# The first stage's gate and value products as seven block products of sums, on pairs of 384-token tiles

## The diff under test

The first stage now runs pair by pair (three pairs of 2 x 384 tokens), each through all six units of hidden columns, 18 units in all. Gate and value are each one chain of seven block products, with the same three banks and the same three work tiles as the second stage. The weights are loaded, summed and split anew for each pair. The operands of a pair (x2: tokens, their sums, and the low parts) are built while the pair before is worked on. Silu on ScalarE replaces the sigmoid and VectorE's product with the gate. The attention loop over the batches is written out.

```diff
+NPAIRS = N // PAIR
+UNITS1 = NPAIRS * U1
+X_FIRST = (B11, T1_, T2_, B21, T3, B22, T4)
+X_LATER = (T1_, T2_, B21, B22, T3, T4, B11)
+INVERT_IN, NORMAL_IN = {1: 2, 2: 3, 3: 4, 4: 5}, {1: 2, 2: 3, 3: 4, 4: 5}
+BUILD_MID = {4: (1, 0, 2), 5: (1, 2, 5), 7: (2, 0, 2), 8: (2, 2, 4), 9: (2, 4, 6), 13: (3, 0, 2), 14: (3, 2, 4), 15: (3, 4, 6)}
+BUILD_END = {5: (1, 5, 7), 9: (2, 6, 7), 15: (3, 6, 7)}
...
@@ TensorE
-            def up1(s, tile, slot):
-                for f in range(FC):
-                    pe.wait_ge(gv_free, 2 * s + f + 1)
-                    for k, ready in ((0, g_ready), (1, v_ready)):
-                        split_products(ps[:, 2 * f + k, 0:T1],
-                                       [(w_cols(slot, k, c * FU + f * P), x_cols(c, tile))
-                                        for c in range(DC)]).then_inc(ready, 1)
...
+            def chain(q, x_slot, w_slot, opening, x_waits=None):
+
                 for a, b, bank, opens in PRODUCTS:
                     dst = ps[:, bank, 0:TS]
+                    if (a, b) == (A11, B11):
+                        opening()
+                    if x_waits is not None:
+                        pe.wait_ge(x2_ready, x2_done(x_waits, b))
+                    if (a, b) == (S2, T2_) and not (isinstance(q, int) and q == 0):
+                        pe.wait_ge(sum_ready, 5 * q)
+                    elif (a, b) == (A12, B21):
+                        pe.wait_ge(p1_copied, q + 1)
...
+            def gate1(k):
+
+                pe.wait_ge(gate_ready, k + 1)
+                if k and k % U1 == 0:
+                    pe.wait_ge(x2_ready, OPS * (k // U1 + 1))
+
+                def opening():
+                    if k:
+                        pe.wait_ge(hidden_ready, 4 * k - 3)
+
+                chain(2 * k, k // U1 % 2, 0, opening, None if k else 0)
+
+            def val1(k):
+
+                pe.wait_ge(val_ready, k + 1)
+                chain(2 * k + 1, k // U1 % 2, 1, lambda: pe.wait_ge(gated_ready, 4 * k + 1))
...
+            for k in range(UNITS1):
+                gate1(k)
+                if k == 0:
+                    mean_square(4)
+                    mean_square(5)
+                if k == 1:
+                    pe.wait_ge(rms_ready, NTS)
+                    pe.wait_ge(x_written, UNITS // 2)
+                if k:
+                    down1(k - 1)
+                val1(k)
...
@@ ScalarE
+            def copy_first(q, taken, count):
+
+                act.wait_ge(prod_ready, OPS * q + P1)
+                if not (isinstance(count, int) and count == 0):
+                    act.wait_ge(taken, count)
+                nc.scalar.activation(p1_c21[:], ps[:, 0, 0:TS], ACT.Copy).then_inc(p1_copied, 1)
...
+            for k in range(UNITS1):
+                if k:
+                    for part in range(3):
+                        upper_val(k, part)
+                copy_first(2 * k, hidden_ready, 4 * k)
+                gate_silu(k)
+                if k == 0:
+                    root(4)
+                    root(5)
+                if k + 1 < UNITS1:
+                    for part in range(3):
+                        upper_gate(k + 1, part)
...
+                if k in BUILD_MID:
+                    n, first, last = BUILD_MID[k]
+                    split_x2(n, X_LATER[first:last])
+                copy_first(2 * k + 1, gated_ready, 4 * k + 4)
+                if k:
+                    upper_out(k)
+                upper_hidden(k)
+                if k in BUILD_END:
+                    n, first, last = BUILD_END[k]
+                    split_x2(n, X_LATER[first:last])
...
@@ VectorE
+            for k in range(UNITS1):
+                if k:
+                    leave_act(k - 1, 2)
+                    leave_act(k - 1, 3)
+                early_sums(2 * k)
+                if k:
+                    leave_val(k, (0, 1))
+                for n in range(1, 4):
+                    late_sum(2 * k, n)
+                if k:
+                    leave_val(k, (2,))
+                    add_y(k - 1, range(4))
+                if k + 1 < UNITS1:
+                    leave_gate(k + 1)
...
+                if k:
+                    add_y(k - 1, range(4, YS))
+                if k in INVERT_IN:
+                    invert_rms(INVERT_IN[k])
+                if k in BUILD_MID:
+                    n, first, last = BUILD_MID[k]
+                    leave_x2(n, X_LATER[first:last])
+                early_sums(2 * k + 1)
+                hide(k, 0)
+                late_sum(2 * k + 1, 1)
+                hide(k, 1)
+                leave_act(k, 0)
+                late_sum(2 * k + 1, 2)
+                hide(k, 2)
+                leave_act(k, 1)
+                late_sum(2 * k + 1, 3)
+                hide(k, 3)
+                if k in NORMAL_IN:
+                    normalise(NORMAL_IN[k])
+                if k in BUILD_END:
+                    n, first, last = BUILD_END[k]
+                    leave_x2(n, X_LATER[first:last])
...
@@ GpSimd
+            for k in range(UNITS1):
+                if k + 1 < UNITS1:
+                    sum_gate(k + 1)
+                    sum_val(k + 1)
...
+                if k in BUILD_MID:
...
+                        sum_x2(n, (0, 1))
+                    elif last > 4:
+                        sum_x2(n, (2, 3))
+                if k:
+                    leave_out(k)
```

More of the change, by code:

```diff
@@ L129, in build @@
[L129 to L134, removed]
+        q_pad = at("q_pad", 43008, [P, PAIRS, 2, S])
+        k_t = at("k_t", 0, [P, PAIRS, S])
@@ L258, in x2_source, with x2_done, w_part, w_ops @@
             return acc1[:, upper, t:t + TS] if op == B21 else acc1[:, upper, t + TS:t + PAIR]
-        Y_DONE = Y_FREE0 + DC * NT1 * (U1 - 1)
-        X1_DONE = 2 * NT1 * (U1 - 1)
+        def x2_done(n, op):
+            return OPS * n + x_order(n).index(op) + 1
+        W_PARTS = (((A11, A12), 0), ((A22, A22), 1), ((S1, S4), 2))
+        def w_part(raw, total, part):
+            if part == 0:
+                return raw[:, :, 0:P]
+            if part == 1:
+                return raw[:, HALF_D:DC, P:FU]
+            return total[:].rearrange("p a c n -> p (a c) n")
+        def w_ops(w, part):
+            first, last = W_PARTS[part][0]
+            return w[:, first:last + 1, :, :].rearrange("p a c n -> p (a c) n")
         block = ctx.enter_context(nc.Block())
@@ L320, in _ @@
                 load_pair(0, c)
[L321 to L326, removed]
+            load_gate(0)
+            load_val(0)
+            load_out(0)
+            for b in range(1, B):
                 for c in range(PAIRS):
@@ L330, in _ @@
                     load_pair(b, c)
[L331 to L334, removed]
+            for k in range(1, UNITS1):
+                if k > 2:
+                    sp.wait_ge(out_ready, k - 1)
+                    load_out(k - 1)
+                if k != 2:
+                    sp.wait_ge(gate_ready, k)
+                    load_gate(k)
+                sp.wait_ge(val_ready, k)
+                load_val(k)
+                if k == 1:
+                    sp.wait_ge(out_ready, k)
+                    load_out(k)
+                    sp.wait_ge(gate_ready, 2)
+                    load_gate(2)
+            sp.wait_ge(out_ready, UNITS1 - 1)
+            load_out(UNITS1 - 1)
             load_w1(0)
@@ L425, in batch_steps, with sum_w1 @@
                         squares(at, place // 4)
-            batch_steps(0, FIRST)
-            with pool.Fori(1, B) as b:
-                batch_steps(b, BODY)
+            for b in range(B):
+                batch_steps(b, BODY if b else FIRST)
             batch_steps(B, DRAIN)
+            def sum_w1(m):
+                pool.wait_ge(w1_loaded, 16 * m + 16)
+                if isinstance(m, int) and m == 0:
+                    pool.wait_ge(gate_ready, UNITS1)
+                else:
+                    pool.wait_ge(w1_ready, m)
+                for part in range(4):
+                    sum_w(w1_raw, w1_sum, w1_step, w1_sum_ready, m, part)
@@ new lines, in sum_x2 @@
+            def sum_x2(n, parts=range(4)):
+                t, first, second = n % NPAIRS * PAIR, x2_sums(n)[:, 0, :, :], x2_sums(n)[:, 1, :, :]
+                lower, upper = acc1[:, 0:HALF_D, :], acc1[:, HALF_D:DC, :]
+                left, right = slice(t, t + TS), slice(t + TS, t + PAIR)
+                for part in parts:
+                    if part == 0:
+                        nc.gpsimd.tensor_tensor(first, lower[:, :, right], lower[:, :, left], ALU.subtract
+                                                ).then_inc(x2_sum_ready, 1)
+                    elif part == 1:
+                        pool.wait_ge(x2_sum_ready, 4 * n + 1)
+                        nc.gpsimd.tensor_tensor(second, upper[:, :, right], first, ALU.subtract).then_inc(x2_sum_ready, 1)
+                    elif part == 2:
+                        pool.wait_ge(x2_sum_ready, 4 * n + 2)
+                        pool.wait_ge(x2_ready, x2_done(n, T1_))
```

(249 more changed lines are left out.)

565 lines of the change are left out of this document (222 added, 343 removed).

## The computation

```python
rms = sqrt(mean(x * x, axis=-1) + 1e-6)          # x: 2304 tokens x 512
xn = x / rms * rms_g
g = xn @ w_gate                                  # 512 x 1536
silu = g * (1 / (1 + exp(-g)))
val = xn @ w_val                                 # 512 x 1536
y = (silu * val) @ w_out                         # 1536 x 512
...
h = maximum(y @ w1[e], 0); out += P[:, e] * (h @ w2[e])   # e = 0 to 7
```

## Baseline

| what | value |
|---|---|
| time, median of 3 runs | 2134.89 us (2134.77 to 2138.89) |
| profiled execution's own time | 2135.89 us |
| its span | 2134.1 us |
| PE busy | 2103.1 us, 99% of the span |
| DVE / ACT / POOL busy | 1466.5 / 643.4 / 470.3 us |
| chain that ended last | PE 91%, DVE 7% |
| POOL sum of 256 columns (L453) | 742 ns each |
| DMA of a 512 KB weight block (w_raw<-w), issue to landing | 4.3 us |

### Its profile

The page is one execution under the profiler, slowest core; times in us unless marked ns, Lnnn a source line. Parts: engine busy times, 40 slices in busy tenths (PEclk is TensorE's granted clock), DMA queues, the critical chain, the costliest instruction groups (busy, mean ns, idle before and its releaser), DMA issues.

```text
span 2134.1 us, 35161 instructions
## 1 busy us (share of the span) xinstructions
PE 2103.1 (99%) x12100; PEld 1932.3 (91%) x12100; DVE 1466.5 (69%) x2620; ACT 643.4 (30%) x1439; POOL 470.3 (22%) x445
## 2 busy tenths in 40 slices
PE   9999999999999999999999999999998999999999
PEld 8889999999988889999898999989897988889888
DVE  7997454554567876666666666666667888888887
ACT  7753221222232222222222222222223333333332
POOL 6632000000121111111111111111122333333332
PEclk9999999999999999999999999999999999999999
DMA  6410100000000101110110111011013212112121
GB/s 188 129 40 1 59 30 0 29 20 10 0 10 31 41 20 39 39 39 20 39 39 20 39 39 39 20 39 39 21 40 99 79 59 77 60 60 78 59 79 59
DMA packets 69871, 97.62 MB, mean 46 GB/s; under 512 B 4544, under 2 KB 43456, under 8 KB 69824
## 3 DMA queue, kind: packets, MB, share of 16 engines
q1 hardware_dynamic: 69824, 97.03, 13.8%
HBM read 92.29 MB, written 4.72 MB: 45 GB/s over the span
## 4 chain that ended last, share of the span: by engine, by line
PE 91%; DVE 7%; issue 1%; ACT 1%; DMA 0%; DVEq 0%; SPq 0%; ACTq 0%
PE ps L617 18%; PE ps L619 18%; PE ps L618 18%; PE ps L693 11%; PE ps L695 11%; PE ps L694 11%; PE ps L540 1%; PE ps L574 1%; DVE row_max L1051 1%; DVE w_lo L1251 1%; DVE denom L1064 1%; DVE act_lo L1183 1%; PE ps L536 0%; DVE acc L1304 0%; DVE acc L1349 0%
## 5 line engine op out<-in xcount | busy, mean ns | idle before, releaser
L1306 DVE SCALAR_TENSOR_TENSOR acc<-ps,prob,acc 128x512 f32<-128x512 f32 x528 | 382.4, 746 | 128.5 <-PE ps L619 128.4
L693 PE MATMUL ps<-x,w_hi 128*128 128x384 f32 x1344 | 455.1, 339 | 13.0 <-DVE w_lo L1251 6.9
L695 PE MATMUL ps<-x,w_lo 128*128 128x384 f32 x1344 | 452.6, 337 | 0.0
L694 PE MATMUL ps<-x,w_hi 128*128 128x384 f32 x1344 | 451.9, 336 | 0.0
L617 PE MATMUL ps<-w_hi,h_hi 128*128 128x512 f32 x1152 | 448.9, 390 | 1.6 <-DVE acc L1306 1.6
L619 PE MATMUL ps<-w_hi,h_lo 128*128 128x512 f32 x1152 | 450.1, 391 | 0.0
L618 PE MATMUL ps<-w_lo,h_hi 128*128 128x512 f32 x1152 | 449.7, 390 | 0.0
L453 POOL TENSOR_TENSOR w_sum<-w_raw 128x256 f32<-128x256 f32 x64 | 47.5, 742 | 1071.6 <-DMA w_raw<-w 1071.6
L693 PEld LDWEIGHTS ps<-x,w_hi 128*128 128x128 f32 x1344 | 253.8, 189 | 26.8 <-issue 15.1
L619 PEld LDWEIGHTS ps<-w_hi,h_lo 128*128 128x128 f32 x1152 | 216.2, 188 | 45.3
L617 PEld LDWEIGHTS ps<-w_hi,h_hi 128*128 128x128 f32 x1152 | 216.3, 188 | 45.0 <-DVE acc L1306 2.3
(11 more groups left out here) (130 smaller groups left out, 3054.9 us busy)
## 6 DMA issues: line engine op xcount, KB each, us to landing
w_raw<-w SPq DMA_DIRECT2D x128, 512.0 KB, 4.3
v_t<-v_win SPq DMA_DIRECT2D x16, 384.0 KB, 4.5
k_t<-kT SPq DMA_DIRECT2D x16, 288.0 KB, 3.0
q_pad<-qT SPq DMA_DIRECT2D x32, 144.0 KB, 4.0
result<-acc SPq DMA_DIRECT2D x5, 768.0 KB, 7.0
w_raw<-w_gate SPq DMA_DIRECT2D x6, 512.0 KB, 3.6
w_raw<-w_val SPq DMA_DIRECT2D x6, 512.0 KB, 4.6
w_raw<-w_out SPq DMA_DIRECT2D x6, 512.0 KB, 5.5
```

The costliest lines, as they stand in the source:

```text
L693: nc.tensor.matmul(dst, hi, x_hi, start=(opens and c == 0), stop=False, skip_group_check=True)
L694: nc.tensor.matmul(dst, hi, x_lo, start=False, stop=False, skip_group_check=True)
L695: last = nc.tensor.matmul(dst, lo, x_hi, start=False, stop=(c == HALF_D - 1), skip_group_check=True)
L1306: nc.vector.scalar_tensor_tensor(out=o, in0=y, scalar=weight, in1=o, op0=ALU.mult, op1=ALU.add).then_inc(o_free, 1)
```

## A guess before measuring

The prediction took TensorE to bound the first stage: 45 us of products saved, against 34 us in seams, 20 in builds and 6 at the opening, gave about 15 us more, 2149 us, range 2108 to 2182.

## Timing with the edit

New time over old: 1.0298, so slower.

The kernel after takes 2200.81 us (median; 2197.58 to 2202.46) against 2135.99 us before: a ratio of 1.0298, 95% interval 1.0286 to 1.0310. It is 64.8 us slower. The profiled execution took 2202.36 us, with a span of 2200.6 us.

What follows compares the result with a forecast made beforehand.

Steps and rivals of the forecast that it cites:

- the seam: First stage, gate chain directly after the previous unit's value chain: about 2 us lost in each of 17, 34 us.
- the builds: Six units also making the next pair's operands: GpSimd's sums and ScalarE's copy come late, 3 to 4 us each, 20 us.
- That is 45 us off the bounding engine: TensorE, first stage: 2,376 products (414.6 us) replace 3,456 (459.6 us), a gain of 45 us.
- -45 + 34 + 20 + 6: Whole kernel, in us: products saved, seam losses, operand builds, later first chain; together about 15 us more.
- the 60 us forecast for them: TensorE's waits and later start in the first stage: 34 us in seams, 20 in builds, 6 at the opening.
- The opening: First chain of the first stage, needing normalised tokens, sums and splits: starts perhaps 6 us later.
- The way to the other side: Engines' queues run ahead: seam under 1 us, builds hidden, most of 45 us kept, near 2105 us; chance of faster 0.28.

## Review

### Why the prediction was wrong

The direction was right and the size was not: about 15 us more were forecast, with 2182 us as the upper end, and 64.8 us were measured.

- The main cause of the loss is that TensorE waits at the hand-overs between the chains, and that its clock falls to half behind many of these waits. In the first stage the waits rose from 7.3 to 72.2 us, and by the starts of its products slower steps and restarts cost about 36 us more, which together ate the 45 us of products saved twice over. With the same work in another order at the seam (the gate chain right behind the value chain of the unit before) and in the builds (the making of the next pair's operands) the kernel took 2155.5 us, 45.3 less; with VectorE's normalising for the later pairs left out as well it took 2132.9 us, 22.6 less again, below the kernel before.

- "That is 45 us off the bounding engine" holds. A unit of the second pair without waits took 22.95 us, where the kernel before needs 25.6 for as many tokens (19.20 us for 576): 2.65 us in each of 18 units, 48 us.

- The seam was sized well. Two microseconds per seam were forecast, with the copy that TensorE needs ready 5.1 us after the value chain's end; in a plain seam the product that needs it started 5.30 us after that end, 2.16 us later than without waits. The reason given, ScalarE's copy behind the rounding of the value weights and VectorE's last sum behind its queue, is what the trace shows, and moving only these in their queues gave 2174.3 us, 26.5 less.

- The builds were named rightly and sized well, 20 us against about 22: in five of the six units TensorE waited 2.9 us for the copy, in one 1.85, against 3 to 4 forecast, and 6.1 us more before the second pair's first chain, which starts at 326.40 us, just after the last of its operands (326.31). GpSimd's sums alone put ahead of the wait for the value weights gave 8.4 us, and more beside the mended seam.

- The step that failed is the sum itself, "-45 + 34 + 20 + 6": it has no term for the clock. It prices all products at 174.5 ns, as the trace of the second stage has them, where the clock was 1.00. The first stage's clock came out at 0.93, and at 1.2 GHz a product took 0.32 us. The profiled run was 66.5 us longer where 15 were forecast; of the 51 us between, the slow clock is about 28 (an estimate from the starts of the products), restarts behind the waits 8 (some 0.17 us for each of 50), waits and later start beyond the 60 us forecast for them 13, and what follows the stage 2. Idle products put into the waits raised the clock from 0.92 to 1.00 between 200 and 400 us and made the kernel 11.7 us faster with 296 products more, so the gaps let it fall. The Trainium skill's page "TensorE: Matmul & The Clock Gate", section "A second HAM failure mode: psum-queue depth-cycling", says of another kernel that short idle times between groups of products made the clock swing between its two levels and that throughput was lost to it; this trace agrees, with 0.93 over the first stage.

- A second term was missing: VectorE's normalising for the later tokens. In four units of the first pair it puts 2.54 us of reciprocal before one chain's sums and 3.15 us of scaling in the seam. As built it showed as a third wait of 1.5 us in three seams; once the seam and the builds were reordered, TensorE waited 3.7 to 5.4 us for VectorE in each of four seams, and leaving the normalising out brought those pairs of chains from 20 to 27 us down to 15.2. With it VectorE is busy for 24.2 us in such a unit, more than the 22.95 us of a unit without waits, so there its amount counts and not only its place.

- The opening was called 6 us. The stage began 8.2 us later, behind a wait of 6.24 us for operands, and its first chain took 20.5 us in place of 7.3, with a second such wait of 4.17 us, two shorter ones, and the clock at half: about 21 us, of which the waits and the late start are part of the 73 us (60 and 13) above and the slow products part of the 28. No run without it was made, so its share is read from the trace alone.

- The way to the other side, queues that run ahead so that the seam costs under 1 us, did not happen: in the plain seam the copy starts at 492.90 us, as the rounding of the weights ahead of it ends (491.95 and 1.04 us long, the ends overlapping).

### What to carry to other kernels

Fewer products pay only if the chain of small copies and sums between them stays hidden: two chains that share banks and work tiles, set back to back, lost 2.2 us per pair here, while in the second stage of the kernel before, with an output block between, a chain ran in 7.33 us without a wait. At such a hand-over, put what the next product waits for first in each queue, and rounding and splits behind it; with the sums of the builds put ahead of a wait for weights, that was worth 45 us. The normalising was left out here and not moved, so what its place is worth is open. And price several new waits of a microsecond or two on TensorE above their length, since the products after them may run at half the clock.

### What the runs showed of the hardware

- More work made the kernel faster. With 296 idle products of 384 columns in front of its waits TensorE kept the full clock (1.00 against 0.92 between 200 and 400 us), and the time fell from 2200.8 to 2189.1 us.
- The clock fell not only at long gaps: behind waits of 0.73, 1.02 and 1.50 us within 8 us, with products at full speed between them, the products stepped 0.32 us apart, from 208 us up to the output block at 213.9 us (granted clock 0.50). The same does not always follow: after waits of 0.73, 1.02 and 1.52 us between 259 and 266.3 us the clock stayed at 1.00, and so it did in plain seams with only the first two.
- Two reorderings were worth more together (45.3 us) than the sum of each alone (26.5 and 8.4 us): with the order of the builds alone TensorE's waits of the stage still added up to 77.9 us, against 78.4 without it, since the first pair gained what the others lost.
- VectorE's split of a hidden quarter (128x384) took 0.55 us, and 1.09 us at 286.41 us of the kernel with the order of the builds alone, while GpSimd's sums of weights ran beside it (286.03 to 289.22 us).
